# Attention of the first half sequence by pairs of heads, with other banks, another order of loads, and later first scores

## The edit

The attention of the first tile uses the pair-of-heads code of the other tiles. It has its own pairs of banks (`early_bank`) for turned probabilities and values, while its scores go to `p_score` and `p_turn`. Its head vectors go from PSUM straight into the split tiles. Its inputs come in two loads per pair, queries with keys and then values, in another order among the weights. The order of all engines ahead of the first tile is written out by hand. Inside the first tile, the four pairs of the next tile start their scores at steps 5, 11, 17 and 23 and not at 0, 6, 12 and 18; the steps at which weights 6 to 15 are split are other ones too. The tiles after the first keep their order.

```diff
-SCORES_AT = [0, 6, 12, 18]
-EARLY = 5
-EARLY_AT = [1, 2, 3, 4, HEADS - 1, HEADS + 1, HEADS + 1, HEADS + 1]
+SCORES_AT = [0, 6, 12, 18]
+FIRST_SCORES_AT = [5, 11, 17, 23]
+EARLY_HIGH, EARLY_LOW = 6, 5
+LOWERED_BY_POOL = ()
+SCALED_BY_POOL = ()
 def weights_at(i):
-    return 2 * i - 12 if i >= len(EARLY_AT) else {5: 0, 6: 2, 7: 3}[i]
+    return {5: 0, 6: 2, 7: 4}.get(i, 2 * i - 8)
...
-        score_bank, turn_bank = [p_score, p_y[0]], [p_turn, p_y[1]]
-        first_bank = [p_h[0], p_h[1], p_y[2], p_y[3]]
+        early_bank = [p_y[0:2], p_h]
+        first_bank = [p_y[2], p_y[3], p_score, p_turn]
...
@@ SyncE @@
-            load_first(0)
-            load_first(1)
-            load_first(2)
+            load_early(0)
+            load_early(1)
+            load_early_values(0)
             load_weights(0)
-            load_first(3)
+            load_early_values(1)
+            load_early(2)
             load_weights(1)
-            load_first(4)
+            load_early(3)
             load_weights(2)
-            load_first(5)
+            load_early_values(2)
             load_weights(3)
-            load_first(6)
-            load_first(7)
+            load_early_values(3)
             sp.dma_start(alpha_sb[:, :], alpha).then_inc(alpha_loaded, DMA)
             load_weights(4)
-            load_pair_in(0, 0, wait=False)
             load_weights(5)
             load_weights(6)
-            load_pair_in(1, 1, wait=False)
+            load_pair_in(PAIRS, 0)
             load_weights(7)
+            load_pair_in(PAIRS + 1, 1)
             load_weights(8)
...
@@ ScalarE @@
-            def exponentials_first(h):
-                act.wait_ge(shifted, h + 1)
-                s = h % ROWS
-                for w in range(NW):
-                    last = act.activation(rows_first[:, s, w, :], rows_first[:, s, w, :], ACT.Exp,
-                                          bias=row_shift[:, s, w:w + 1],
-                                          accum_out=row_sum[:, s, w:w + 1])
-                last.then_inc(exp_done, 1)
+            def take_early(n):
+                act.wait_ge(head_ready, n + 1)
+                for e in range(2):
+                    for b in range(2):
+                        last = act.activation(by_chunk(x_hi, n, e, b), by_head(early_bank[n % 2], e, b), ACT.Copy)
+                    last.then_inc(x_half_done, 1)
...
+            exponentials(0, 0)
+            exponentials(1, 1)
+            split_weights(0)
+            copy_turned(0, 0, early=True)
+            take_early(0)
+            copy_turned(1, 1, early=True)
+            take_early(1)
+            split_weights(1)
+            exponentials(2, 2)
+            split_weights(2)
+            exponentials(3, 3)
+            split_weights(3)
+            copy_turned(2, 2, early=True)
+            take_early(2)
+            copy_turned(3, 3, early=True)
+            take_early(3)
+            split_weights(4)
+            split_weights(5)
...
@@ VectorE @@
+            def split_early(n):
+                for e in range(2):
+                    dve.wait_ge(x_half_done, 2 * n + e + 1)
+                    for b in range(2):
+                        last = dve.tensor_tensor(by_chunk(x_lo, n, e, b), by_head(early_bank[n % 2], e, b),
+                                                 by_chunk(x_hi, n, e, b), ALU.subtract)
+                last.then_inc(x_part_done, 1)
...
+            mask_scores(0, 0, 0, early=True)
+            mask_scores(1, 1, 0, early=True)
+            normalise(0, 0, early=True)
+            normalise(1, 1, early=True)
+            split_early(0)
+            mask_scores(2, 2, 0, early=True)
+            split_early(1)
+            mask_scores(3, 3, 0, early=True)
+            normalise(2, 2, early=True)
+            normalise(3, 3, early=True)
+            split_early(2)
+            split_early(3)
...
@@ TensorE @@
             def up(t, f, first=False, chunks=range(KC)):
...
-                if first and AHEAD <= f < AHEAD + 2:
-                    pe.wait_ge(g_done, H_FREE + f - AHEAD + 1)
-                elif not (first and f < AHEAD):
+                if first and f in (2, 3):
+                    pe.wait_ge(masked, 2 * PAIRS)
+                elif not (first and f < AHEAD + 2):
                     pe.wait_ge(g_done, n + 1)
...
+            keep_clock(12)
+            score(0, 0, early=True)
+            keep_clock(5)
+            score(1, 1, early=True)
+            pe.wait_ge(ident_ready, 1)
+            keep_clock(14)
+            turn(0, 0, early=True)
+            keep_clock(3)
+            values(0, 0, early=True)
+            keep_clock(3)
+            score(2, 2, early=True)
+            turn(1, 1, early=True)
+            keep_clock(3)
+            values(1, 1, early=True)
+            keep_clock(4)
+            up(0, 0, True, [0])
+            score(3, 3, early=True)
+            up(0, 0, True, [1])
+            keep_clock(12)
+            up(0, 1, True, [0])
+            up(0, 1, True, [1])
+            turn(2, 2, early=True)
+            up(0, 2, True, [0])
+            values(2, 2, early=True)
+            up(0, 2, True, [1])
+            turn(3, 3, early=True)
+            up(0, 0, True, [2])
+            values(3, 3, early=True)
+            up(0, 1, True, [2])
+            up(0, 2, True, [2])
+            up(0, 3, True, [0, 1, 2])
```

More of the change, by code:

```diff
@@ L34 @@
 WQ = 3 * CHUNK
-WK = MEM + WQ + LEFT + RIGHT
-NW = 4
-TOK = NW * WQ
+TOK = 4 * WQ
 TPB = SEQ // TOK
@@ L120, in g_lo_at, with build @@
     return g_hi_at(f) + 1
-def build(nc, qkv, pair_qkv, weights, halves, alpha, out):
+def build(nc, pair_qkv, weights, halves, alpha, out):
     x2 = nc.dram_tensor("x2", (P, KC, TILES * TOK), F32, kind="Internal").ap()
@@ L172, in build @@
         attn = at("attn", place["pair_raw"], [P, 2, QUADS, 2, KEYS])
[L173 to L185, removed]
+        pair_mask = at("pair_mask", place["attn"], [P, TPB, QUADS, KEYS], mybir.dt.bfloat16)
         zeros = g_lo[:, 0, :]
@@ L320, in steps_of, with after, turned_of, by_row @@
                     if (kind == "up" and n < PERIODS) or (kind == "down" and n > 0)]
-        def after(step, lag):
-            return [p for p, s in enumerate(SCORES_AT) if s + lag == step]
+        def after(step, lag, first):
+            return [p for p, s in enumerate(FIRST_SCORES_AT if first else SCORES_AT) if s + lag == step]
+        def turned_of(n):
+            return pt[:, n % 2, 0:TURNED]
+        def by_row(p):
+            return attn[:, p % 2].rearrange("p g e k -> p (g e) k")
+        def each_row(stat, p):
+            return stat[:, p % 2, :].rearrange("p (r o) -> p r o", o=1).to_broadcast([P, 2 * QUADS, KEYS])
+        def by_chunk(x, p, e, b):
+            return x[D * e:D * e + D, p, :].rearrange("d (i b r) -> d b i r", b=2, r=CHUNK)[:, b]
+        def by_head(bank, e, b):
+            return bank[e][D * b:D * b + D, 0:TOK // 2].rearrange("d (i r) -> d i r", r=CHUNK)
         def up_bank_first(f, first):
@@ L385, in store_quad, with tile @@
                     sp.dma_start(out[:, rows + i, bass.ts(half, NT)], totals[j][:, i, :]).then_inc(quad_stored[q], DMA)
-            def tile(t, weights=False, more=True):
+            def tile(t, first=False, more=True):
                 for k in range(len(STEPS)):
                     for i in range(EARLY_LOADS, FB):
-                        if weights and weights_at(i) - 6 == k:
+                        if first and weights_at(i) - 6 == k:
                             load_weights(i)
-                    for p in after(k, 4):
+                    for p in after(k, 4, first):
                         if more or p < 2:
-                            load_pair_in(PAIRS * t + p + 2, (p + 2) % PAIRS, wait=not (weights and p < 2))
+                            load_pair_in(PAIRS * (t + 1) + p + 2, (p + 2) % PAIRS)
                 store_y(t)
-            load_first(0)
-            load_first(1)
-            load_first(2)
+            load_early(0)
+            load_early(1)
+            load_early_values(0)
             load_weights(0)
-            load_first(3)
+            load_early_values(1)
+            load_early(2)
             load_weights(1)
-            load_first(4)
+            load_early(3)
             load_weights(2)
-            load_first(5)
+            load_early_values(2)
             load_weights(3)
-            load_first(6)
-            load_first(7)
+            load_early_values(3)
             sp.dma_start(alpha_sb[:, :], alpha).then_inc(alpha_loaded, DMA)
             load_weights(4)
-            load_pair_in(0, 0, wait=False)
             load_weights(5)
             load_weights(6)
-            load_pair_in(1, 1, wait=False)
+            load_pair_in(PAIRS, 0)
             load_weights(7)
+            load_pair_in(PAIRS + 1, 1)
             load_weights(8)
-            tile(0, weights=True)
+            tile(0, first=True)
             with sp.Fori(1, TILES - 2) as t:
@@ L478, in _, with lower, scale @@
```

(168 more changed lines are left out.)

122 lines of the change are left out of this document (35 added, 87 removed).

## What the kernel has to compute

```python
# attention, for each chunk of 32 queries: 16 keys to the left, 8 to the right
q_c = q[:, :, c_start:c_end]
k_full = concatenate([mem_k, k[:, :, max(0, c_start - 16):min(S, c_end + 8)]], axis=2)
v_full = concatenate([mem_v, v[:, :, max(0, c_start - 16):min(S, c_end + 8)]], axis=2)
scores = matmul(q_c, k_full.transpose(0, 1, 3, 2)) / sqrt(64)
a = exp(scores - max(scores, axis=-1))
a = a / (sum(a, axis=-1) + 1e-09)
out[:, :, c_start:c_end] = matmul(a, v_full)
# layer 1: 3072 x 512, hidden 2048
h = x @ w_in
g = maximum(h, 0.0) + alpha * minimum(h, 0.0)
x = g @ w_out
# layer 2, the same shapes
h = x @ w_in
g = h * (1.0 / (1.0 + exp(-1.702 * h)))
out = g @ w_out
```

## The kernel as it stood

| | before |
|---|---|
| median of 3 runs | 1098.57 us |
| the profiled execution's own time | 1099.06 us |
| its span | 1097.3 us |
| PE busy | 1082.6 us (99%) |
| DVE busy | 704.4 us (64%) |
| ACT busy | 416.6 us (38%) |
| POOL busy | 413.8 us (38%) |

### Its profile

The page is one execution under the profiler, slowest core; times in us unless marked ns, Lnnn a source line. Parts: engine busy times, 40 slices in busy tenths (PEclk is TensorE's granted clock), DMA queues, the critical chain, the costliest instruction groups (busy, mean ns, idle before and its releaser), DMA issues.

```text
span 1097.3 us, 20617 instructions
## 1 busy us (share of the span) xinstructions
PE 1082.6 (99%) x8043; PEld 978.0 (89%) x8043; DVE 704.4 (64%) x1022; ACT 416.6 (38%) x734; POOL 413.8 (38%) x323
## 2 busy tenths in 40 slices
PE   8899999999999999999999999999999999999997
PEld 7799999999999999999999988888888888888886
DVE  7665554555545646535635344778987698797778
ACT  7543333333333333333333145335345244344330
POOL 5561232333343333313326222454333273334234
PEclk9899999999999999999999999999999999999999
DMA  9540533544535435413333076666777666677545
GB/s 268 180 182 1 182 127 122 193 155 167 186 104 193 153 116 212 135 60 129 121 129 137 1 259 192 192 194 191 261 220 255 196 190 198 194 240 220 167 143 171
DMA packets 80853, 184.75 MB, mean 168 GB/s; under 512 B 5504, under 2 KB 10624, under 8 KB 80768
## 3 DMA queue, kind: packets, MB, share of 16 engines
q1 hardware_dynamic: 63616, 145.78, 41.1%
q10 hardware_dynamic: 17152, 37.75, 9.4%
HBM read 141.57 MB, written 41.94 MB: 167 GB/s over the span
## 4 chain that ended last, share of the span: by engine, by line
PE 94%; DVE 3%; issue 1%; ACT 1%; POOL 0%; POOLq 0%; DVEq 0%; ACTq 0%
PE p_h L1212 8%; PE p_y L1230 8%; PE p_y L1232 8%; PE p_y L1231 8%; PE p_h L1214 8%; PE p_h L1213 8%; PE p_y L1240 6%; PE p_y L1241 6%; PE p_y L1242 6%; PE p_h L1241 3%; PE p_h L1240 3%; PE p_h L1242 3%; PE p_score L1191 2%; PE p_score L1241 2%; PE p_turn L1241 2%; PE p_turn L1240 2%
## 5 line engine op out<-in xcount | busy, mean ns | idle before, releaser
L537 POOL TENSOR_TENSOR gs_lo<-hidden,gs_hi 128x1024 fp32r<-128x1024 f32 x60 | 154.5, 2578 | 273.8 <-ACT gs_hi L744 273.8
L465 POOL TENSOR_TENSOR g_lo<-g_raw,g_hi 128x384 fp32r<-128x384 f32 x112 | 121.0, 1080 | 312.9 <-ACT g_hi L627 312.8
L893 DVE TENSOR_SCALAR g_raw<-p_h,alpha_sb 128x384 f32<-128x384 f32 x126 | 77.5, 615 | 222.5 <-PE p_h L1214 218.9
L1230 PE MATMUL p_y<-g_hi,w_hi 128*128 128x384 f32 x512 | 176.1, 344 | 0.1
L1212 PE MATMUL p_h<-x_hi,w_hi 128*128 128x384 f32 x504 | 173.3, 344 | 0.0
L1232 PE MATMUL p_y<-g_hi,w_lo 128*128 128x384 f32 x512 | 171.5, 335 | 0.0
L1231 PE MATMUL p_y<-g_lo,w_hi 128*128 128x384 f32 x512 | 171.1, 334 | 0.0
L1214 PE MATMUL p_h<-x_hi,w_lo 128*128 128x384 f32 x504 | 169.3, 336 | 0.0
L1213 PE MATMUL p_h<-x_lo,w_hi 128*128 128x384 f32 x504 | 169.2, 336 | 0.0
L627 ACT ACTIVATE g_hi<-g_raw 128x384 fp32r<-128x384 f32 x128 | 67.2, 525 | 258.3 <-DVE g_raw L895 258.3
L1240 PE MATMUL p_y<-gs_hi,down_ring 128*128 128x512 f32 x336 | 130.9, 390 | 0.9 <-DVE rest L1009 0.9
(11 more groups left out here) (147 smaller groups left out, 2016.6 us busy)
## 6 DMA issues: line engine op xcount, KB each, us to landing
up_ring<-pairs SPq DMA_DIRECT2D x84, 512.0 KB, 4.3
down_ring<-pairs SPq DMA_DIRECT2D x84, 512.0 KB, 4.3
pair_raw<-pair_qkv SPq DMA_DIRECT2D x28, 960.0 KB, 6.3
pairs<-pair_split ACTq DMA_DIRECT2D x16, 1024.0 KB, 5.0
pairs<-pair_split ACTq DMA_DIRECT2D x16, 768.0 KB, 3.6
w_ring<-weights SPq DMA_DIRECT2D x16, 512.0 KB, 5.3
w_raw<-halves ACTq DMA_DIRECT2D x16, 512.0 KB, 7.2
x<-y_out SPq DMA_DIRECT2D x32, 192.0 KB, 3.0
```

Source lines behind the costliest of these rows:

```text
L465: pool.tensor_tensor(g_lo[:, f % GRING, :], g_raw[:, f % 2, :], g_hi[:, f % GRING, :], ALU.subtract).then_inc(g_lo_done, 1)
L537: pool.tensor_tensor(gs_lo[:, j], source, gs_hi[:, j], ALU.subtract).then_inc(gs_lo_pool, 1)
L893: dve.tensor_scalar(g, h, 0.0, alpha_sb[:, f:f + 1], ALU.min, ALU.mult).then_inc(part_done, 1)
L1230: pe.matmul(o, w_hi[:, f, cols], g_hi[:, s, :], start=(f == 0), stop=False)
```

## A guess before measuring

TensorE has work all the time from 54 us, so time saved ahead comes off the end: 6.5 + 3.5 = 10 us less at best, one or two perhaps taken back, giving 1090.0 us, range 1086.0 to 1095.0.

## Measured

The kernel now needs 0.67% less time.

The kernel after takes 1092.59 us (median of 4 runs, 1092.14 to 1095.23), against 1098.82 us before (4 runs): 6.2 us less, a ratio of 0.9933 with a 95% interval of 0.9905 to 0.9961. The kernel before scatters more: in two further series of 13 runs, which stand beside the experiments with medians of 1099.67 and 1099.31 us, it took between 1098.4 and 1105.8 us, at mean clocks of 0.990 to 0.998.

What follows compares the result with a forecast made beforehand.

Steps and rivals of the forecast that it cites:

- the two terms of the sum: Time ahead of 54 us: 6.5 us less in the first tile's attention plus 3.5 us less from 37.1 to 54 us.
- First term: Attention of eight heads, 4.47 to 37.1 us: by pairs, VectorE becomes the limit at 20.5 us; 6.5 us less.
- The step from there to 30.5 us: Last pair's turning, copying, values and splitting behind VectorE's work, taking some 5 us, to about 30.5 us.
- the forecast's sum: Gains ahead of 54 us: 6.5 + 3.5 = 10 us less, at best.
- Second term: From 37.1 to 54 us: about 6 us lost, later scores remove the wait, GpSimd's splits cost about 2.5; 3.5 us less.
- 2.5 us for GpSimd: Blocks 4 and 5, split behind the last pair, ready at about 34 and 37 us, costing TensorE about 2.5 us.
- The low clock: From 37.1 to 54 us: mean granted clock 0.80, which with TensorE's 3.2 us wait loses about 6 us.
- The rival: First-tile attention: pairs overlap badly, last ready near 45 us, kernel about 1104 us; no own chance, slower given 0.06.

## Afterwards

### Why the prediction was right in the whole, and where its terms were not

**The main cause of the gain is the later start of the next tile's first scores.** The kernel before with this alone took 1093.56 us against 1099.67 us, 6.1 us less; the whole change took 1092.59 us against 1098.82 us, 6.2 us less. That it works through VectorE is read from the traces: the chain of work that ended last in the kernel before runs through the next pair's work on VectorE and then ScalarE's queue. No run moved VectorE's part of this work and left TensorE's where it was. The forecast was 1090 us with a range of 1086 to 1095 us. The direction and the range held, the forecast of some 9 us less was too high, and the two terms of the sum were wrong in opposite ways: 6.5 and 3.5 us were forecast, about 1 us on top of 6.1 us was measured. That the sum came near was in part luck, since the two errors took most of each other away.

**First term: the attention ahead of the first tile is done 6.5 us sooner.** This was to be the larger part; it is worth about 1 us of the whole time, the difference between the kernel with later scores alone (1093.56 us) and the whole change (1092.59 us), whose ratios to before (0.9940 and 0.9933) have overlapping intervals, so that even this 1 us is not firm. VectorE's amount of work was sized well: it was busy 19.4 us, where 20.5 us were reckoned. (The subtraction's "up to 1.07 us" was the mean of four; the longest took 1.15 us.) Its last probabilities were ready at 25.5 us, as 5 and 20.5 us add up to, but that is partly luck: VectorE began at 6.6 us, stood idle for 2.4 us on the way, and had 2.9 us of splitting still before it. The step from there to 30.5 us failed, the last pair's way through turning, copying, values and splitting in 5 us. In the profiled run the last vectors were ready at 36.2 us, against 37.0 us before. In the run with nine products with zeros where TensorE waits for GpSimd, in which the clock did not fall, they were ready at 34.3 us (32.83 us and 1.46 us of splitting), and with weight blocks 1 and 2 split earlier at 32.1 us, so that the way itself took 6.6 us. Two orders of work cost the rest:

- ScalarE makes the high part of weight block 1 only behind the values of pairs 0 and 1 (19.14 us), although it idled before; GpSimd needs 3.1 us a block and has block 2's low part ready at 26.8 us. TensorE's queue has the first products of block 2 ahead of the values of pair 2 and of turning pair 3, so it waits 1.7 us and these two come late. With ScalarE's high parts of blocks 1 and 2 made in its idle time, the vectors were ready at 32.1 us and the kernel took 1090.55 us; with TensorE doing these two ahead of block 2 instead, 1091.11 us.
- What is won there is partly given back at blocks 4 and 5, whose high parts ScalarE makes behind the last pair. The prediction had this, at 2.5 us. With blocks 1 and 2 split earlier, TensorE waits 1.7 us for them; in the profiled run of the kernel after, at its low clock, it did not wait for them. Making these high parts in idle time too brought 1.45 us more (1089.10 us). That kernel, with the high parts of all four blocks made earlier, is 10.2 us below the 1099.31 us of before: the 10 us of the forecast's sum can be had, though made up of other parts, but the order of the queues in the change as it is does not let them through.

**Second term: 3.2 us of waiting and about 3 us of low clock, less 2.5 us for GpSimd, leave 3.5 us.** It was worth 6.1 us. The place was right, the reason only half. In the kernel before, VectorE works through the next pair's softmax between the leaky steps of the first four blocks, so that these take 10.6 us and not 5.9 us; ScalarE's high parts and copies stand behind them, and TensorE's values and first down product behind those. The first down product started at 51.68 us before and at 43.90 us with later scores alone. The first results of the tile are copied out at 111.67 us and at 105.24 us, 6.4 us apart: of the 7.8 us, the pair's turning and values, which TensorE then does behind that product, take back 1.1 us (0.24 and 0.83 us).

The low clock was put down as a loss of its own, and in the trace it was next to none. With the 3.2 us gap filled by extra products, the clock in 45 to 50 us was 1.00 and not 0.50, and the time did not fall (ratio 1.0001, 0.9986 to 1.0017): TensorE had what it had at full speed sooner, and waited 2.3 us for ScalarE's copy. The Trainium skill, page "TensorE: Matmul & The Clock Gate", section "HAM oscillation — how this bites in real kernels", counts the extra time as the throttled time multiplied by one half. By that rule the 6.8 us at 0.50 in the trace of before (44.4 to 51.2 us) would be an estimate of 3.4 us; the run with the filled gap does not agree. In the profiled run of after, the 10 us at 0.50 did lengthen the span, by 2.4 us against the run with zeros in the gap, about half of the 5 us (an estimate) that the same rule would give.

**The rival, the pairs overlapping badly and all ready at 45 us (1104 us),** did not come true: up to the last probabilities at 25.5 us VectorE was busy 16.6 of 19.0 us, its waits of 4.1 and 3.7 us came only behind them, and the last vectors were ready at 34 to 36 us.

Left open: how often the kernel after falls to the low clock, and why. One of four runs did clearly, and the others have no trace. And the attention by pairs was measured only on top of the later scores: what it would bring to the kernel before without them is not known.

### What to carry to other kernels

When the next tile's side work begins in the start-up of the first tile, look at the engine that turns products into the next operands (here VectorE's leaky steps): here 4.7 us put between its first steps moved the first dependent product by 7.8 us, though TensorE showed only a wait of 3.2 us. A wait with a low clock behind it need not be two losses: fill the gap once, and see whether the time moves. And where an early stage is made shorter, check the side chain that feeds the stage behind it (a weight block: 1.06 us on ScalarE, then 3.1 us on GpSimd), and where its steps stand in each in-order queue.

### What the hardware showed beside that

The same subtraction on VectorE with two SBUF inputs (128x384) took 0.56 us while GpSimd was idle (at 7.80 us in the trace of after) and 0.94 us while GpSimd made low parts (at 21.19 us there); before, with GpSimd busy, it took up to 1.15 us. In the kernel with weight blocks 1 and 2 split earlier, GpSimd is idle from 20.5 to 23.3 us, and the subtraction of the same pair takes 0.56 us. This agrees with the Trainium skill, page "SBUF — State Buffer", section "SBUF: two separate sides": VectorE operations with two SBUF inputs and GpSimd operations that read SBUF take turns on one shared pair of ports. Two lines of the timeline of after, and the one of that kernel:

```profile
7.80 0.56 DVE L841 TENSOR_TENSOR attn<-attn,pair_shift 128x384 f32<-128x384 f32 x1
...
21.19 0.94 DVE L841 TENSOR_TENSOR attn<-attn,pair_shift 128x384 f32<-128x384 f32 x1
```

```profile
21.17 0.56 DVE L841 TENSOR_TENSOR attn<-attn,pair_shift 128x384 f32<-128x384 f32 x1
```

The load rate was the other surprise: from 4.47 to 10 us the transfers of after moved 411 GB/s, where those of before moved 265 GB/s, which was also the prediction's price, with the transfer engines busy in both (DMA shares of 1.02 and 1.06). The packets of the first 10 us hold 3.6 KB on the mean in after and 2.0 KB before (3.13 MB in 870 and 2.05 MB in 1048); whether that is the reason, no run tells. TensorE shows no wait for a load in the trace of after, although a pair's inputs are larger than those of two heads were.
